# Weight lots, output copies, a projection and blends moved between steps of a fused attention, expert and channel-mix kernel

## The diff under test

- All of lots 0 to 11 are split in the last expert step (g = 4). Before, lots 0 to 3 were in step 3, at slots 3, 4, 5 and 11.
- Blends 2 and 3 of the first half move from step 3 to slots 0 and 1 of step 4.
- The output tiles of step 4 with odd m are copied by ScalarE, the others by VectorE. Before, VectorE copied all.
- Four V tiles in step -1 and two in step 0, where it was three and three.
- Both parts of the second head's projection are in slot 0 of step 0; before, the second part was in slot 1, behind the first score tile.
- In half 0, the order behind the k groups is: r 0, all lots left, r 1, v 0, four blends, v 1, four blends, r 2, v 2. The add of the next blend is issued ahead of the cast and low part of this one. Before, all three r came first, with the lots among them, and then v 0, v 1, v 2, with three, three and two blends behind them, one blend at a time.

```diff
             E_STEPS = range(-1, LAST + 1)
-            PROJECT = [(0, range(DC)), (1, range(DC))]
             X_AT = range(1, 1 + DC)
+            TOGETHER = [(0, 0)]
...
-                if ph > 1 or t >= len(PROJECT) or not e_scores_in(g + ph):
-                    return None
-                n, chunks = PROJECT[t]
-                return ph, 1 - ph, n, chunks, chunks[-1] == DC - 1
+                if ph > 1 or t > 1 or not e_scores_in(g + ph) or (t == 1 and (g, s - 1) in TOGETHER):
+                    return []
+                return [(ph, 1 - ph, n) for n in ((0, 1) if (g, s) in TOGETHER else (t,))]
...
-            LOT_AT = {(LAST - 1, 3): 0, (LAST - 1, 4): 1, (LAST - 1, 5): 2, (LAST - 1, 11): 3,
-                      **{(LAST, 7 + n): 4 + n for n in range(LOT_V - 4)}}
-            NOW_AT = {(LAST - 1, NT + c): c for c in range(DC)}
+            LOT_AT = {(LAST, 3): [0], (LAST, 4): [1], (LAST, 7): [2, 3], (LAST, 8): [4], (LAST, 9): [5, 6],
+                      **{(LAST, 10 + n): [7 + n] for n in range(LOT_V - 7)}}
+            NOW_AT = {(LAST - 1, NT): 0, (LAST - 1, NT + 1): 1, (LAST, 0): 2, (LAST, 1): 3}
...
                 if g == -1:
-                    return dict(zip(slots(g), V[:HT]))
+                    return dict(zip(slots(g), V[:4]))
                 if g == 0:
-                    return dict(zip(range(1, 1 + HT), V[HT:]))
+                    return dict(zip(range(1, 3), V[4:]))
...
+            def kept_by_act(g, c):
+                return g == LAST and c[2] % 2 == 1
...
+                        if c and c[0] == "O" and kept_by_act(g, c):
+                            a, m = c[1:]
+                            act.wait_ge(spare_filled, c_spare(g, c))
+                            act.copy(xT[:, (g // 2 - 1) * DC + m, 1 + a * HALF:1 + (a + 1) * HALF],
+                                     score[s % 2][:, 1, 0:HALF]).then_inc(out_kept_act, 1)
...
-            LOT_PACE = [12, 12, 12, 12, 12, 13, 14, 15, 16, LOTS, LOTS, LOTS]
+            LOT_PACE = [12, 12, 12, 12, 12, 13, 14, 15, 16]
...
-            def r_extras(p, t):
-
-                if p == 0:
-                    got = [("lot", n) for n in range(LOT_PACE[FC + t], LOT_PACE[FC + t + 1])] if t < OT else []
-                    ahead = [m for m in mix_list(0) if m[0] == 1]
-                    return got + [("mix", m) for m in ahead[3 * (t - OT):3 * (t - OT + 1)] if t >= OT]
-                return []
+            def behind(p):
+
+                if p > 0:
+                    return [("r", t) for t in range(OT)] + [("v", t) for t in range(OT)]
+                ahead = [m for m in mix_list(0) if m[0] == 1]
+                return [("r", 0), ("lots", list(range(LOT_PACE[FC], LOTS))), ("r", 1), ("v", 0), ("mixes", ahead[:DC]),
+                        ("v", 1), ("mixes", ahead[DC:]), ("r", 2), ("v", 2)]
...
+                        elif kind == "mixes":
+                            add_before(p, what[0], i)
+                            for m, following in zip(what, what[1:] + [None]):
+                                if following:
+                                    add_before(p, following, i)
+                                mix_rest(p, m, i)
```

More of the change, by code:

```diff
@@ L813, in lsh_moe_channel_mix @@
             out_kept = sem("out_kept")
+            out_kept_act = sem("out_kept_act")
             g_step = sem("g_step")
@@ L891, in sides_of @@
                 for s in slots(g):
-                    pr = projects(g, s)
-                    if pr and pr[4]:
-                        got.append(("T", pr[1], pr[2]))
+                    got += [("T", h, n) for _, h, n in projects(g, s)]
                     if s in r_at(g):
@@ L927, in lsh_moe_channel_mix @@
             c_vg = per_pair(lambda g: [c for c in spares_of(g).values() if c[0] == "V"])
-            c_out = per_pair(lambda g: [c for c in spares_of(g).values() if c[0] == "O"])
+            def kept_by_act(g, c):
+                return g == LAST and c[2] % 2 == 1
+            c_out = {by: per_pair(lambda g, by=by: [c for c in spares_of(g).values() if c[0] == "O" and kept_by_act(g, c) == by])
+                     for by in (False, True)}
             c_side = per_pair(sides_of)
             c_prep = per_pair(lambda g: [c[1:] for c in sides_of(g) if c[0] == "T"])
-            before_slot = {(g, projects(g, s)[1:3]): s for g in E_STEPS for s in slots(g) if projects(g, s)}
+            before_slot = {(g, x[1:]): s for g in E_STEPS for s in slots(g) for x in projects(g, s)}
             c_slot = per_pair(lambda g: list(range(SLOTS)) if e_scores_in(g) else [])
@@ L966, in wait_kept @@
                 else:
-                    eng.wait_ge(out_kept, c_out(g, c))
+                    by = kept_by_act(g, c)
+                    eng.wait_ge(out_kept_act if by else out_kept, c_out[by](g, c))
             def last_spare(g, s):
@@ L1054, in wait_mixed, with project @@
                         pe.wait_ge(y_stored, c_half(*stored[-1]))
-                def project(g, s):
-                    ahead, h, n, chunks, last = projects(g, s)
+                def project(g, s, ahead, h, n):
                     pair = g + ahead
@@ L1066, in project @@
                         wait_mixed(g, s)
-                    for c in chunks:
+                    for c in range(DC):
                         if ahead and pair == 2 and n == 0 and c < DC - 1:
@@ L1071, in project @@
                             pe.wait_ge(x_lo_last, 1)
-                        ins = product(proj_bank[n][:, 0:HALF], [(wqk_h[:, c, e, :], wqk_l[:, c, e, :], x_h[:, c, off(n)], x_l[:, c, off(n)])],
+                        ins = product(proj_bank[n][:, 0:HALF],
+                                      [(wqk_h[:, c, e, :], wqk_l[:, c, e, :], x_h[:, c, off(n)], x_l[:, c, off(n)])],
                                       first=c == 0, last=c == DC - 1)
-                    if last:
-                        ins.then_inc(e_side, 1)
+                    ins.then_inc(e_side, 1)
                 def spread_rinv(g, n):
@@ L1181, in _ @@
                     for s in slots(g):
-                        if projects(g, s):
-                            project(g, s)
+                        for pr in projects(g, s):
+                            project(g, s, *pr)
                         if s in r_at(g):
@@ L1211, in _ @@
                     for s in slots(g):
-                        pr = projects(g, s)
-                        if pr and pr[4]:
-                            h, n = pr[1:3]
+                        for ahead, h, n in projects(g, s):
                             act.wait_ge(e_side, c_side(g, ("T", h, n)))
-                            if n == 0 and g + pr[0] > 0:
-                                act.wait_ge(e_scored, c_slot(g + pr[0] - 1, h * NT + NT - 1))
+                            if n == 0 and g + ahead > 0:
+                                act.wait_ge(e_scored, c_slot(g + ahead - 1, h * NT + NT - 1))
                             act.copy(e_kk[h][:, off(n)], proj_bank[n][:, 0:HALF]).then_inc(e_hi, 1)
@@ L1256, in _ @@
                             act.copy(wo_h[:, c, :], wo_raw[:, c * DM:(c + 1) * DM]).then_inc(wo_hi, 1)
-                        if (g, s) in LOT_AT:
-                            n = LOT_AT[g, s]
+                        for n in LOT_AT.get((g, s), []):
                             act.wait_ge(mlp_loaded[n % RING], 16 * (n // RING + 1))
@@ L1264, in _ @@
                                 act.wait_ge(mu_loaded, 32)
-                                act.wait_ge(out_kept, c_out(LAST - 1, ("O", 0, DC - 1)))
+                                act.wait_ge(out_kept, c_out[False](LAST - 1, ("O", 0, DC - 1)))
                             if c >= 2:
@@ L1321, in _ @@
                     for s in slots(g):
-                        pr = projects(g, s)
-                        if pr and pr[4]:
-                            h, n = pr[1:3]
+                        for _, h, n in projects(g, s):
                             dve.wait_ge(e_hi, c_prep(g, (h, n)))
@@ L1369, in _ @@
                             if c == 0:
+                                dve.wait_ge(mu_loaded, 32)
+                                dve.tensor_scalar(one_mu[:, :, :], mu[:, :, :], -1.0, 1.0, ALU.mult, ALU.add).then_inc(one_mu_ready, 1)
                                 dve.wait_ge(one_mu_ready, 1)
@@ L1383, in _ @@
                             make_gate(GATE_AT[g, s])
-                        if c and c[0] == "O":
+                        if c and c[0] == "O" and not kept_by_act(g, c):
                             a, m = c[1:]
@@ L1602, in step @@
                             split_lot(what) if kind == "lot" else mix(p, what, i)
[L1603 to L1611, removed]
+                    for kind, what in behind(p):
+                        if kind == "r":
+                            act.wait_ge(r_filled, d_t(p, what, i))
+                            act.wait_ge(res_free[what], i * 32 + 16 * (1 + p))
```

(31 more changed lines are left out.)

## The program it belongs to

```python
def _moe_ref(x, w_gate, wq, wk, wv, wo):        # x [2, 768, 512], 4 experts of 64, top 2
    w = softmax of the 2 largest of x @ w_gate
    for e in range(E):
        q, k, v = x @ wq[e], x @ wk[e], x @ wv[e]
        scores = where(causal, -1e9, scale * (q @ k.T))
        ye = softmax(scores) @ v @ wo[e]
        out += (w of e where e is chosen) * ye

def _moe2_ref(x, mu_k, mu_r, w_k, w_v, w_r):     # d_ff 1024
    x_prev = x shifted by one token
    xk = mu_k * x + (1.0 - mu_k) * x_prev
    xr = mu_r * x + (1.0 - mu_r) * x_prev
    k = np.maximum(xk @ w_k, 0.0)
    v = k * k @ w_v
    r = 1.0 / (1.0 + np.exp(-(xr @ w_r)))
    return r * v
```

## The kernel as it stood

| what | value |
|---|---|
| median of 3 runs | 581.48 us |
| profiled execution, its own time | 580.78 us |
| span of the profile | 579.0 us |
| TensorE (PE) busy | 546.3 us, 94% |
| TensorE weight loads (PEld) busy | 435.5 us, 75% |
| VectorE (DVE) busy | 381.1 us, 66% |
| ScalarE (ACT) busy | 342.2 us, 59% |

### One profiled run, no edit

One profiled execution on the slowest core, in us unless ns is written; L12 is line 12 of the kernel. 1 busy time (PEld: TensorE's weight loads), 2 busy tenths in 40 slices (PEclk: granted clock), 3 DMA queues, 4 the chain that ended last, 5 costly groups with the idle time before them and its releaser, 6 DMA issues. The chain is left out here.

```text
span 579.0 us, 9796 instructions
## 1 busy us (share of the span) xinstructions
PE 546.3 (94%) x3328; PEld 435.5 (75%) x3328; DVE 381.1 (66%) x790; ACT 342.2 (59%) x733; POOL 30.7 (5%) x48
## 2 busy tenths in 40 slices
PE   6899999999999999979999999769998989999997
PEld 5667777777767777579778878538986968988986
DVE  2887777777777777604654355647787894793482
ACT  2798787888888777615685645644653760650420
POOL 2000000000000000100131001010100000000000
PEclk9999999999999999999999999989999989999999
DMA  6654545353635360222232522103120001001001
GB/s 178 170 146 120 139 112 138 104 155 86 161 80 161 80 179 1 75 54 55 54 64 48 128 55 56 54 20 108 38 74 37 19 1 37 18 2 37 18 1 54
DMA packets 25619, 45.18 MB, mean 78 GB/s; under 512 B 4080, under 2 KB 11760, under 8 KB 25456
## 3 DMA queue, kind: packets, MB, share of 16 engines
q1 hardware_dynamic: 25184, 43.94, 28.7%
q10 hardware_dynamic: 400, 0.79, 0.6%
HBM read 17.97 MB, written 4.72 MB: 39 GB/s over the span
## 5 line engine op out<-in xcount | busy, mean ns | idle before, releaser
L699 DVE TENSOR_REDUCE smin<-score 128x1 f32<-128x768 f32 x96 | 91.9, 957 | 40.9 <-PE score L521 36.3
L614 ACT ACTIVATE prob<-score,sbias,ssc 128x768 f32<-128x768 f32 x96 | 95.4, 993 | 11.2 <-DVE sbias L702 8.5
L628 ACT COPY probT<-turned 128x384 f32<-128x384 f32 x144 | 63.8, 478 | 35.7 <-PE turned L533 35.6
L533 PE MATMUL turned<-ident,prob 128*128 128x128 f32 x576 | 78.7, 272 | 0.7 <-ACT probT L628 0.6
L520 PE MATMUL score<-arena 128*128 128x384 f32 x192 | 74.1, 386 | 4.8 <-ACT prob L614 3.1
L533 PEld LDWEIGHTS turned<-ident,prob 128*128 128x128 f32 x576 | 68.4, 140 | 5.4 <-issue 1.7
L553 PE MATMUL mixed<-probT,v_nat 128*64 128x384 f32 x360 | 68.0, 499 | 0.0
L521 PE MATMUL score<-arena 128*128 128x384 f32 x192 | 64.8, 337 | 0.0
L520 PEld LDWEIGHTS score<-arena 128*128 128x128 f32 x192 | 36.0, 188 | 31.7 <-issue 26.8
L1241 ACT ACTIVATE e_prob<-score,e_smin 128x128 f32<-128x128 f32 (+5 forms) x48 | 30.5, 636 | 23.3 <-DVE e_smin L1340 21.2
L1340 DVE TENSOR_REDUCE e_smin<-score 128x1 f32<-128x128 f32 (+5 forms) x48 | 29.6, 619 | 21.2 <-PE score L1103 21.2
(11 more groups left out here) (164 smaller groups left out, 1068.6 us busy)
## 6 DMA issues: line engine op xcount, KB each, us to landing
arena<-arena SPq DMA_DIRECT2D x45, 192.0 KB, 3.3
arena<-early SPq DMA_DIRECT2D x32, 192.0 KB, 3.5
early<-early SPq DMA_DIRECT2D x32, 192.0 KB, 3.0
qk<-in_qT_dram SPq DMA_DIRECT2D x16, 192.0 KB, 3.3
v_nat<-in_v_dram SPq DMA_DIRECT2D x8, 384.0 KB, 3.3
out_dram<-res SPq DMA_DIRECT2D x12, 256.0 KB, 2.0
qk<-in_kT_dram SPq DMA_DIRECT2D x15, 192.0 KB, 3.7
mlp_raw<-in_w_k_dram SPq DMA_DIRECT2D x8, 256.0 KB, 3.1
```

The source lines that it names most:

```text
L533: ins = pe.transpose(turned[half][:, j * P:(j + 1) * P], prob[s % 2][:, half, j * P:(j + 1) * P], ident[:, :])
L614: act.activation(prob[s % 2][:, :, :], score[s % 2][:, :, 0:HALF], ACT.Exp, bias=sbias[:, s % 2, :], scale=ssc[:, s % 2, :], accum_out=ssu ...
L628: act.copy(*turned_copy(p, s, half)).then_inc(probT_act, 1)
L699: dve.tensor_reduce(smin[:, b, :], score[b][:, :, 0:HALF], AX.XY, ALU.min).then_inc(min_ready, 1)
```

## On the chip

New time over old: 0.9705, so faster.

The changed kernel takes 564.33 us (median of 4 runs, 563.97 to 564.47) beside 581.62 us for the kernel before in the same series (580.53 to 581.87). The ratio is 0.9705, 95% interval 0.9689 to 0.9722: 17.3 us faster. The profiled execution took 564.29 us, its span is 562.5 us, 16.5 us shorter than the span of before.

A forecast was written before the change was run, and what follows sets the result against it. TensorE, 94% busy, was taken to set the pace, so its idle time at three places counted. The terms summed as 581.5 - 4.0 - 3.0 + 3.2 - 4.1 = 573.6; the forecast was 574.5 us, range 570.5 to 579.

The forecast's parts named there:

- step 3's gain: Expert stage: moving four lots and two blends out was to take 3 us off some 7 us of TensorE idle time.
- gains that would meet other waits: Whole kernel: some of the summed gain was expected to meet other waits, so 574.5 us was said instead of 573.6.
- slow matmuls at the expert start: Projection behind the first head's wait: 12 matmuls take 3.90 us, elsewhere 2.33; 0.8 us was to come off.
- Expert start: Start of expert stage: projection and one V tile ahead of the 3.23 us wait; 3.2 us off, plus 0.8 for slow matmuls.
- Step 4: Last expert step: late lots were to delay output tiles about 1.7 us and ScalarE's copies another 1.5; 3.2 us added.
- copies shared with ScalarE: Last expert step: output copies in ScalarE's queue were to wait with it for late lot loads, adding another 1.5 us.
- Halves 0 and 1: Blends ahead of the third reciprocal were to remove waits of 1.77 and 0.3 us and about 2 of 2.42; 4.1 us off.
- The way to a slower kernel: Lots delay output copies near 10 us in step 4; expert start's wait moves behind second head's moves: 583 us, slower chance 0.04.

## Afterwards

### Why the prediction was wrong

The forecast was 574.5 us, range 570.5 to 579; measured were 564.3 us. Direction, places and the one place that got worse were right. The size of step 3's gain was wrong, and the price of the slow TensorE clock was left out but for 0.8 us. The sum of the forecast's terms was 573.6 us; 0.9 us were put on top for gains that would meet other waits, and no such loss appeared.

**Main cause, step 3 of the expert stage.** It was to give 3 us and gave 8.72 (36.25 to 27.53 us). The forecast saw that TensorE, VectorE and ScalarE release one another in turn there and took under half of TensorE's 7 us of idle time. In fact nearly all of the moved work stood in that chain. A lot (a block of weights split into a high and a low part) is a cast of 0.60 us on ScalarE, and then a subtraction of 0.69 us on VectorE that waits for it; with the order of each engine fixed, the reduction or copy behind has to wait for both, and the Exp waits for the reduction. The second lot of step 3, kernel before (VectorE and ScalarE, in order of time):

```profile
363.15 0.61 ACT L1260 CAST arena<-mlp_raw 128x512 fp32r<-128x512 f32 x1
363.79 0.69 DVE L1366 TENSOR_TENSOR arena<-mlp_raw,arena 128x512 fp32r<-128x512 f32 x1 [1.46 <-ACT arena L1260]
364.87 0.95 DVE L1340 TENSOR_REDUCE e_smin<-score 128x1 f32<-128x768 f32 x1
365.85 0.90 ACT L1241 ACTIVATE e_prob<-score,e_smin 128x768 f32<-128x768 f32 x1 [0.35 <-DVE e_smin L1340]
```

Four lots are 5.2 us by these durations. With them put back alone, step 3 grew by 4.93 us. With the two blends put back alone (two ScalarE and two VectorE operations each, 2.3 us a blend, 4.5 for both), it grew by 3.79 us. 4.93 + 3.79 = 8.72, the whole of it. Waits of 2.21 and 1.14 us near the end of the step came back with the blends and not with the lots. The half clock told of next has no part in the 8.72: in the kernel before it began at 384.4 us, and what still stood before the end of the step on VectorE, the last Exp, the cast and the subtraction of lot 3, did not wait for the matmuls that it slowed. Its cost falls into step 4.

**The TensorE clock.** The forecast priced slow matmuls at the expert start at 0.8 us and no others. In the kernel before three stretches of 3.4 us ran at 1.2 GHz behind waits of 3.23 us, of 2.21 and 1.14 us, and of 2.42 us, and by half their length cost 1.7 us each, 5.1 us in all; in the changed kernel there is none in the expert stage or the channel mix. That idle time brought them on is shown for two of the three: with 12 and 9 needless matmuls put in front of the first and the last wait and nothing else changed, the stretches behind those two were gone, the one behind the unfilled wait stayed, the two places got 1.56 and 1.54 us shorter, and the kernel took 579.04 us beside 581.65. The middle one went and came with its wait: with the lots put back into step 3 there was neither, with the blends put back there were both. The Trainium skill, TensorE: Matmul & The Clock Gate, section "HAM oscillation — how this bites in real kernels", says that TensorE's clock is cut again when it waits long for a transfer, so that what follows starts slow. The trace agrees at 257.63 us, where the wait was for a transfer; in the two other places the clock fell in the same way behind waits for ScalarE (2.21 and 2.42 us).

**Expert start.** 4.0 us were forecast off by filling the wait, and 5.04 came off. With this part alone the kernel took 576.37 us beside 580.91, and the stretch took the same 36.67 us as in the full change. The forecast took 0.8 us of the 1.57 by which 12 slow matmuls shrank (3.90 to 2.33 us with the wait filled); with all of it the sum is 4.8, and 0.2 us are not traced further.

**Step 4.** 3.2 us were to be added by late lots, and 3.27 were. With the lots put back, step 4 was 3.10 us shorter, so the lots account for nearly all of it. That the net figure fits so well is partly luck: the step also lost the slow matmuls behind step 3's waits (18 matmuls in 4.02 us before, in 2.40 after) and took in two blends, neither of which the forecast counted, and the two nearly cancelled (21.46 us with the lots put back, 21.29 before). ScalarE's wait for a lot's load (1.54 us) and the output tile that waits behind it are there (ScalarE, then VectorE, after):

```profile
388.00 0.62 ACT L1266 CAST arena<-mlp_raw 128x512 fp32r<-128x512 f32 x1 [1.54 <-DMA mlp_raw<-in_w_k_dram]
```

```profile
388.65 0.69 DVE L1366 TENSOR_TENSOR arena<-mlp_raw,arena 128x512 fp32r<-128x512 f32 x1 [1.38 <-ACT arena L1266]
389.26 0.55 DVE L1391 COPY xT<-score 128x384 f32<-128x384 f32 x1
```

TensorE waited 1.47 us for that copy. The forecast put the blame on copies shared with ScalarE; with all of them on VectorE again the step took 24.27 us beside 24.56 and the kernel 564.82 beside 564.33, so the sharing is neither cost nor gain, since VectorE's queue holds the same waits.

**Halves 0 and 1.** 4.1 us were forecast from three waits (0.30, 1.77 and 2 of 2.42 us) and 6.11 came. The waits shrank by 3.97 us as forecast, the last to 0.52; the rest is the half clock behind the last (1.7 us by half its length, 1.54 with the matmuls added ahead of that wait) and about half a microsecond not traced further. With the new order alone the kernel took 575.53 us beside 580.91 and the channel mix 165.23 us, as in the full change.

**The way to a slower kernel** that the forecast named (each lot holding up the output copies, near 10 us in step 4, and the start's wait only moved to the second head's transfers) did not come. Something like its second part was seen only where TensorE reached step 1's transfers 1.10 us too early, with the matmuls added.

What stays open is how long the half clock lasts: behind the same 2.21 us wait of step 3 it was 3.4 us in the profile of before and with the matmuls added, 6.8 us with the new order of half 0 alone, and 10 us with the blends put back and with the expert start alone. The 10 us are most of why the profile of the blends' kernel is longer than expected (its median 571.07 us where 567.6, or 569.3 with a short stretch, was forecast), but an execution of it with only some 3.4 us at half clock took 570.36 us. What a stretch costs from one execution to the next stays open with it.

### What to carry to other kernels

Where engines hand a tile around in turn, price work inserted between the links as the sum of both engines' times, cast plus dependent subtraction, not as the idle time it seems to fit into (5.2 us of lots cost 4.93 here, 4.5 us of blends 3.79); then move it to a step whose bound is TensorE alone. When a long wait of TensorE goes (2.2 to 3.2 us here), look at the granted clock behind it in one-microsecond windows and take half of any stretch at 1.2 GHz as an estimate of what it adds (1.7 us here, where 1.54 and 1.56 were measured). An engine's share of busy time tells of neither: the sum of VectorE's and ScalarE's busy time hardly moved while the kernel lost 17 us.

### What the runs showed of the hardware

Adding 21 matmuls made the kernel faster, 579.04 beside 581.65 us: in the profile they kept TensorE at 2.4 GHz over two waits. Waits of 1.24, 1.14 and 1.47 us in step 4 of the changed kernel (TensorE busy 19.12 of 24.56 us) were followed by no half clock, the one of 2.21 us near the end of step 3 was in all five profiles that have it. The stretch at half clock lasted 3.4 us in some kernels and 6.8 or 10 us in others. Where it fell on matmuls with slack it cost nothing: with the expert start alone, it came at 446.6 us, behind the wait of 1.77 us (which in the kernel before had none behind it), and the wait for Exp was 0.87 us in place of 2.42; that channel mix took 169.76 us beside 171.38.
